# Swapping which engine makes the two thresholds of a tile pair in a top-threshold attention, and moving two small key scalings

**Trace summary.** How to read it: one execution, slowest core, us unless ns; L and a number is a source line. 1 busy time by engine, 2 the same in 40 slices (tenths; PEclk the granted TensorE clock), 3 DMA queues, 4 the chain that set the end, 5 groups by cost and what they waited for, 6 DMA issues and landing times.

```text
span 897.1 us, 16879 instructions
## 1 busy us (share of the span) xinstructions
PE 865.2 (96%) x6248; PEld 718.7 (80%) x6248; DVE 634.2 (71%) x1286; ACT 566.3 (63%) x1040; POOL 331.4 (37%) x425
## 2 busy tenths in 40 slices
PE   6799999999989999999999899999999999999998
PEld 4566666666667889898899798999899899899896
DVE  4999999999955633614431999767767767767765
ACT  2778898787866533424442876667667667667664
POOL 2555677555534601102110433323323323323322
PEclk9999999999999999999999999999999999999999
DMA  6623413343000100000001710000000000000000
GB/s 169 176 68 81 109 43 83 90 106 114 10 1 13 36 1 1 2 1 1 1 12 31 252 36 1 35 1 1 36 1 1 36 1 1 35 0 0 35 0 35
DMA packets 30394, 37.16 MB, mean 41 GB/s; under 512 B 4720, under 2 KB 18544, under 8 KB 30320
## 3 DMA queue, kind: packets, MB, share of 16 engines
q1 hardware_dynamic: 29920, 35.90, 14.3%
q10 hardware_dynamic: 400, 0.30, 0.1%
HBM read 31.46 MB, written 4.72 MB: 40 GB/s over the span
## 4 chain that ended last, share of the span: by engine, by line
PE 38%; issue 21%; POOL 10%; ACT 1%; DVE 1%; POOLq 0%; ACTq 0%
PE h_ps L943 12%; PE y_ps L1076 11%; POOL w_lo L487 10%; PE f_ps L1136 7%; PE m_ps L1052 6%; PE lt_ps L1088 1%; PE o_ps L1014 1%; ACT p_sb L551 0%; DVE ln_lo L809 0%; DVE g_lo L888 0%; ACT ln_hi L588 0%; POOLq L486 0%; DVE g_hi L886 0%; ACT u L679 0%; ACT w_hi L511 0%
## 5 line engine op out<-in xcount | busy, mean ns | idle before, releaser
L487 POOL TENSOR_TENSOR w_lo<-w_raw,w_hi 128x512 fp32r<-128x512 f32 x96 | 135.0, 1406 | 298.6 <-ACT w_hi L663 298.4
L540 ACT ACTIVATE expd<-s_ps,ntop 128x576 f32<-128x576 f32 x144 | 105.6, 741 | 55.4 <-DVE ntop L749 55.4
L663 ACT CAST w_hi<-w_raw 128x512 fp32r<-128x512 f32 x96 | 59.7, 622 | 119.2 <-PE f_ps L1136 118.2
L872 DVE SCALAR_TENSOR_TENSOR g<-u,z 128x384 f32<-128x384 f32 x96 | 63.3, 660 | 95.7 <-ACT u L679 95.7
L1052 PE MATMUL m_ps<-y_hi,w_lo 128*128 128x384 f32 x384 | 131.0, 341 | 0.0
L1052 PE MATMUL m_ps<-y_lo,w_hi 128*128 128x384 f32 x384 | 129.8, 338 | 0.0
L1052 PE MATMUL m_ps<-y_hi,w_hi 128*128 128x384 f32 x384 | 128.5, 335 | 0.0
L1136 PE MATMUL f_ps<-w_hi,g_hi 128*128 128x512 f32 x288 | 114.2, 396 | 4.0 <-DVE g_lo L888 3.2
L749 DVE TENSOR_REDUCE ntop<-s_ps 128x1 f32<-128x576 f32 x144 | 106.8, 757 | 14.1 <-PE s_ps L974 9.9
L765 DVE SCALAR_TENSOR_TENSOR kept<-s_ps,thresh,expd 128x576 f32<-128x576 f32 x144 | 112.1, 816 | 6.6 <-POOL thresh L426 3.5
L974 PE MATMUL s_ps<-k_sb,q_sb 64*128 64x288 f32 x512 | 96.5, 460 | 18.2 <-DVE kept L765 17.4
(11 more groups left out here) (88 smaller groups left out, 1744.9 us busy)
## 6 DMA issues: line engine op xcount, KB each, us to landing
q_sb<-q_t SPq DMA_DIRECT2D x28, 288.0 KB, 5.0
v_sb<-v_main SPq DMA_DIRECT2D x16, 256.0 KB, 3.2
stage<-w_in SPq DMA_DIRECT2D x16, 256.0 KB, 2.8
w_raw<-w_out SPq DMA_DIRECT2D x8, 512.0 KB, 5.6
out<-o_sb SPq DMA_DIRECT2D x5, 768.0 KB, 3.5
k_sb<-k_t SPq DMA_DIRECT2D x21, 144.0 KB, 4.6
stage<-w_in SPq DMA_DIRECT2D x4, 512.0 KB, 7.8
stage<-w_out SPq DMA_DIRECT2D x4, 512.0 KB, 6.5
```

What stands on the lines that cost most here:

```text
L487: nc.gpsimd.tensor_tensor(w4[1][:, n % 2, :], w4_raw[:, n % F2, :], f32(w4[0][:, n % 2, :]), ALU.subtract).then_inc(w4lo_made, 1)
L540: nc.scalar.activation(expd[:, tile % 2, :].rearrange("p (a b) -> p a b", a=2), s_ps[tile % 2][:, :, 0:HALF], ACT.Exp, bias=ntop[:, tile % ...
```

**Old kernel.**

- median of 3 runs: 900.24 us (900.02 to 900.76)
- profiled execution: 898.82 us, its span 897.1 us
- busy PE / DVE / ACT / POOL: 865.2 / 634.2 / 566.3 / 331.4 us
- `ntop` on DVE, x144: 757 ns each
- `expd` on ACT, x144: 741 ns each
- `kept` on DVE, x144: 816 ns each
- `thresh` on DVE, x72: 204 ns each
- `thresh` on POOL, x72: 288 ns each
- attention: from the start to about 257 us

**Task.**

```python
# 4 batches x 8 heads, 576 queries and keys, head size 64, float32
scores = (1 / 8) * q @ k.T
thresh = max(scores, axis=-1) - tau
scores = where(scores >= thresh, scores, -1e9)
attn = exp(scores - max(scores, axis=-1))
attn = attn / (sum(attn, axis=-1) + 1e-9)
x = attn @ v                       # to (2304, 512)
h = x @ w_in                       # 512 -> 1024, SoLU and layer norm with g_ln, @ w_out
out = softplus(y @ w_in2) @ w_out2 # 512 -> 2048 -> 512
```

**Change tried.** GpSimd now makes the threshold of the first tile of each double, behind that tile's maximum, and VectorE that of the second, behind the second maximum. GpSimd scales only the first images' keys of the first two pairs ahead of its loop; the second images' keys follow in the loop at u = 2, behind the threshold and the probabilities of that step.

```diff
-            for image, loaded in enumerate((k_head, k_in)):
-                for pair in range(2):
-
-                    pool.wait_ge(loaded[pair], 16 * len(k_pieces(pair)))
-                    nc.gpsimd.tensor_scalar(k_sb[:, pair, image, :], k_sb[:, pair, image, :], 1.0 / 8, 1.0,
-                                            ALU.mult, ALU.mult).then_inc(k_scaled, 1)
-
-            def make_threshold_b(u):
-
-                pool.wait_ge(top_made, 2 * u + 2)
-                col = slice((2 * u + 1) % 4, (2 * u + 1) % 4 + 1)
+            def scale_first_keys(pair, image):
+
+                pool.wait_ge((k_head, k_in)[image][pair], 16 * len(k_pieces(pair)))
+                nc.gpsimd.tensor_scalar(k_sb[:, pair, image, :], k_sb[:, pair, image, :], 1.0 / 8, 1.0,
+                                        ALU.mult, ALU.mult).then_inc(k_scaled, 1)
+
+            for pair in range(2):
+                scale_first_keys(pair, 0)
+
+            def make_threshold_a(u):
+
+                pool.wait_ge(top_made, 2 * u + 1)
+                col = slice(2 * u % 4, 2 * u % 4 + 1)
                 nc.gpsimd.tensor_scalar(thresh[:, col], ntop[:, col], -1.0, tau_sb[:, 0:1], ALU.mult, ALU.subtract
-                                        ).then_inc(thresh_b, 1)
+                                        ).then_inc(thresh_a, 1)
...
                 if u < DOUBLES:
-                    make_threshold_b(u)
+                    make_threshold_a(u)
                 for group in complete(u - 1):
                     probabilities(group)
+                if u == 2:
+                    for pair in range(2):
+                        scale_first_keys(pair, 1)
...
-            def make_threshold_a(u):
-                col = slice(2 * u % 4, 2 * u % 4 + 1)
-                dve.wait_ge(top_made, 2 * u + 1)
+            def make_threshold_b(u):
+                col = slice((2 * u + 1) % 4, (2 * u + 1) % 4 + 1)
+                dve.wait_ge(top_made, 2 * u + 2)
                 nc.vector.tensor_scalar(thresh[:, col], ntop[:, col], -1.0, tau_sb[:, 0:1], ALU.mult, ALU.subtract
-                                        ).then_inc(thresh_a, 1)
+                                        ).then_inc(thresh_b, 1)
...
                 if u < DOUBLES:
                     maximum(b)
-                    make_threshold_a(u)
+                    make_threshold_b(u)
                 for group in complete(u - 1):
                     invert(group)
```

**Predicted.** Attention was taken as bound by one VectorE loop without slack. A 3.5 to 4.2 us start gain against 4.3 to 7.2 us plus 0 to 1 us lost was netted at about +1.2 us: 901.4 us, range 898.6 to 904.5.

**Effect.** Change in run time: -0.44%.

The changed kernel takes 896.25 us (median of 6 runs, 894.73 to 897.54) against 900.13 us for the kernel before beside it: the ratio is 0.9956, with an interval of 0.9943 to 0.9969. That is 3.9 us or 0.44% faster. The forecast was 901.4 us in a range from 898.6 us, so the time lies outside the range, on the other side.

The account below looks back on a forecast made before the run.

Parts of the forecast that it names:

- The gain at the start: First double: the second tile's keep no longer idles 3.51 us behind GpSimd's key scaling; 3.5 to 4.2 us gained once.
- the scaling was to go where GpSimd has some 3 us: GpSimd's loop: the second images' key scaling moves to a place with some 3 us of room.
- the size of the loss in each double: Attention loop: 0.09 to 0.15 us lost in each of 48 doubles with a reciprocal, 0 to 1 us from the other 24.
- VectorE's threshold start 0.18 us later: Every double: the threshold must wait for the second maximum's end and a signal, starting about 125.56 instead of 125.38.
- The order on VectorE: First keep needs no VectorE threshold; it starts 0.12 us behind it, giving back the 0.18, unless a reciprocal stands between.
- The upper end of the loss: Attention loop: 0.15 us for each of 48 reciprocals, 7.2 us, and up to 1 us from the other 24 doubles.
- The counter-case: Loop: ScalarE's exponential binds the keep, so the later threshold costs nothing and the start's gain stays: 896.5 us; faster had 0.17.

**Why the prediction was wrong.**

The forecast was 901.4 us, 1.2 us slower, as a gain of 3.5 to 4.2 us once and a loss of 4.3 to 8.2 us over the 72 doubles. The kernel became 3.9 us faster, to 896.25 us. (A double is two tiles; a keep is VectorE's product of the exponential with "score is at least the threshold", which needs the tile's threshold.)

**Main cause of the measured gain: the scaling left GpSimd's path to its first threshold.** Before, GpSimd made the first of its thresholds, that of the second tile, only behind the scaling of the second images' keys, whose last load it awaited until 12.70 us, and VectorE stood for 3.51 us ahead of that tile's keep. With the scaling moved alone the kernel took 894.41 us against 899.89, ratio 0.9943 (0.9929 to 0.9956), which is the full gain. With the thresholds swapped alone it took 902.0 us, slower, because then the first tile's keep is the one held, until 13.79 us. The swap is not what made the kernel faster.

**The gain at the start was seen rightly and was a little larger.** It was put at 3.5 to 4.2 us and measured 4.37 us at the second double: 3.89 us from the keep, and most of the rest since TensorE no longer makes its next scores at a lower clock after standing (four score products took 1.17 us behind the wait and 0.76 ahead of it). With the scaling moved alone the gain was 4.43 us at double 6. In the changed kernel it was 3.90 there. One reading of the prediction missed here: the scaling was to go where GpSimd has some 3 us, but at double 2, behind the three products with the inverse sums, it pushed GpSimd's next threshold back, and a keep came 0.17 us later. The rest of the difference is the unexplained idle time of 0.34 us.

**The step that failed is the size of the loss in each double.** The prediction had VectorE's threshold start 0.18 us later, at 0.09 us behind the end of the second maximum. It took those 0.09 us from another pair, a keep behind a threshold. The trace of the changed kernel shows the threshold 0.79 us behind the start of a maximum of 0.76: 0.03 us behind its end, and 0.12 us later than before. With that later wait alone, and the threshold still the first tile's, the median step was 0.13 us longer and the kernel took 904.33 us, so the delay is real but a third smaller than forecast.

**Those 0.06 us, 72 times over, are 4.3 us, and decided the sign of the forecast.** With 0.12 us in place of 0.18 its own sum would have been a gain of some 3.6 us. The order on VectorE was read rightly: the first keep no longer reads VectorE's threshold and starts right behind it, or behind the reciprocal that follows. Counted anew, doubles with a reciprocal lose 0.09 - 0.06 = 0.03 us and those without gain about 0.05. The steps show just that, 3.42 and 3.34 us, against 3.39 for both with the scaling moved alone. Over the last 65 doubles this makes 43 x 0.03 - 22 x 0.05 = 0.19 us; measured were 222.18 - 221.96 = 0.22 us. Where the forecast had a loss of 4.3 to 8.2 us the loop lost almost nothing, and the gain at the start stayed.

**The sum had loose ends too.** Its own terms add up to between 4.3 - 4.2 = 0.1 and 8.2 - 3.5 = 4.7 us slower, with 2.4 in the middle, and not 1.2; no term gives the faster end of the range, 898.6 us. The upper end of the loss, 0.15 us for each reciprocal and up to 1 us from the doubles without one, had no support in a row. Of the 72 doubles 47 have a reciprocal, and not 48: the last one follows the loop.

**The counter-case had the right time for a wrong reason.** It said 896.5 us if the exponential held the keep and the later threshold cost nothing. The later threshold is not free: it costs 0.13 us a double where the next keep reads it. In doubles with a reciprocal the exponential does not hold the keep either: with the reciprocal put ahead of the threshold they went from 3.42 to 3.34 us and the kernel took 891.23 us. What gave the time back is the swap of roles, which took the threshold's own latency off the first keep. That its time is so near to the measured 896.25 us is in part luck: by the traces the gain at the end of attention is 3.77 us, at the end of the kernel 3.1, and some 0.8 us of the measured 3.9 goes with the granted clock.

The Trainium skill, "VectorE: DVE Perf Modes", section "The DRAIN you can't avoid", states that in a measured chain of VectorE copies the semaphores cost nothing extra. For the pair of this kernel, a maximum and a threshold, the instruction starts 0.12 us later when it awaits the one directly ahead, and here the measurement decides. The same section says that a next instruction that is not held starts before the one ahead has finished; the trace agrees, with the threshold before the change starting 0.09 us before the maximum's end.

What stays open: the single idle time of 0.34 us at double 5, and whether the changed kernel is truly slower than the one with the scaling alone (896.25 and 894.41 us, overlapping intervals of the ratios; 0.75 us apart at the end of attention in one trace each).

**What to carry to other kernels.**

Look at the head of each helper engine's program: a short task placed ahead of the loop that awaits a late load holds everything behind it, and here that one wait was worth 4.4 us, the swap of roles in all 72 steps about nothing. When an instruction of a tight in-order loop must await the one directly ahead, measure the distance for that pair in the trace, since an error of 0.06 us, taken over from another pair, was 4.3 us over the 72 doubles. Put an independent short instruction into that gap: the reciprocal ahead of the threshold was worth 5.0 us more, 891.23 against 896.25 us, of which 3.3 us lie in the last 65 doubles. It was tried only in the kernel with the roles swapped, where the threshold awaits the maximum directly ahead.

**What the runs showed of the hardware that was not expected.**

The distance from an instruction's end to the start of its reader on VectorE is not one number: the threshold came 0.03 us behind the end of the maximum, the keep 0.09 us behind the end of the threshold. Holding one keep for 3.5 us also made the next four score products 0.41 us longer, 1.17 us for 0.76, as TensorE's granted clock fell from 1.00 to 0.65 in the stretch from 14 to 16 us and 0.50 in the next.
